# The fifth up-projection product as 64-row products on both row halves of TensorE

**Profile.** The page is one execution under the profiler, slowest core; times in us unless marked ns, Lnnn a source line. Parts: engine busy times, 40 slices in busy tenths (PEclk is TensorE's granted clock), DMA queues, the critical chain, the costliest instruction groups (busy, mean ns, idle before and its releaser), DMA issues.

```text
span 1176.2 us, 34828 instructions
## 1 busy us (share of the span) xinstructions
PE 1106.2 (94%) x11426; PEld 1000.5 (85%) x11426; DVE 859.7 (73%) x1757; ACT 544.0 (46%) x973; POOL 674.3 (57%) x494
## 2 busy tenths in 40 slices
PE   5665898999999999999999999999999999999995
PEld 2332598999999999999999999999999999999995
DVE  6899698796979969697896969889696643333331
ACT  6854434545353453635445363444534333333332
POOL 1035467485775848567584866758576573434343
PEclk9787899999999999999999999999999999999998
DMA  9998357554565546555554555555553565444322
GB/s 307 282 322 234 105 89 117 65 128 68 85 116 80 123 61 131 76 86 112 77 124 72 92 106 88 116 73 109 86 80 65 82 140 64 63 52 52 46 28 22
DMA packets 213452, 124.20 MB, mean 106 GB/s; under 512 B 144663, under 2 KB 205615, under 8 KB 211630
## 3 DMA queue, kind: packets, MB, share of 16 engines
q0 software_dynamic: 45024, 46.59, 27.6%
q1 hardware_dynamic: 168270, 75.39, 27.2%
HBM read 38.85 MB, written 59.63 MB: 84 GB/s over the span
## 4 chain that ended last, share of the span: by engine, by line
DVE 48%; PE 41%; ACT 5%; issue 4%; DVEq 1%; DMA 0%; POOL 0%; SPq 0%; PEldq 0%; ACTq 0%
DVE hidden L879 11%; DVE prod L650 10%; DVE late L815 9%; PE psum L1096 6%; PE psum L1098 6%; PE psum L1099 6%; PE psum L1082 4%; PE psum L1081 4%; PE psum L1080 4%; PE psum L1079 4%; PE psum L1078 4%; PE psum L1016 2%; PE psum L1037 2%; DVE late L650 1%; ACT hidden L506 1%
## 5 line engine op out<-in xcount | busy, mean ns | idle before, releaser
L401 POOL DMA_INDIRECT out_rows<-late,xg x238 | 392.4, 1649 | 345.3 <-ACT late L520 209.3
L879 DVE SCALAR_TENSOR_TENSOR hidden<-psum,hidden 128x512 f16<-128x512 f32 x476 | 325.9, 688 | 256.2 <-ACT hidden L506 253.6
L506 ACT ACTIVATE hidden<-psum 128x512 f16<-128x512 f32 x476 | 283.9, 597 | 486.5 <-PE psum L1082 475.7
L1096 PE MATMUL psum<-w2s,hidden 128*128 x1904 | 468.4, 246 | 0.9 <-DVE hidden L879 0.4
L1098 PE MATMUL psum<-w2s,hidden 128*128 x1904 | 468.4, 246 | 0.0
L1099 PE MATMUL psum<-w2s,hidden 128*128 x1904 | 468.3, 246 | 0.0
L1078 PE MATMUL psum<-st,w1s 128*128 128x256 f16 x832 | 226.8, 273 | 0.7 <-DMA st<-sorted_rows 0.7
L1080 PE MATMUL psum<-st,w1s 128*128 128x256 f16 x832 | 226.8, 273 | 0.0
L1081 PE MATMUL psum<-st,w1s 128*128 128x256 f16 x832 | 226.8, 273 | 0.0
L1082 PE MATMUL psum<-st,w1s 128*128 128x256 f16 x832 | 226.8, 273 | 0.0
L1079 PE MATMUL psum<-st,w1s 128*128 128x256 f16 x832 | 226.8, 273 | 0.0
(11 more groups left out here) (177 smaller groups left out, 1167.6 us busy)
## 6 DMA issues: line engine op xcount, KB each, us to landing
xb<-in_x SPq DMA_DIRECT2D x12, 1344.0 KB
out_rows<-zeros SPq DMA_DIRECT2D x19, 576.0 KB, 8.7
st<-sorted_rows SPq DMA_TRANSPOSE x312
st<-in_moe_w SPq DMA_DIRECT2D x5, 768.0 KB, 9.7
out_rows<-late,xg POOLq DMA_INDIRECT x238
wb<-in_weight_gen SPq DMA_DIRECT2D x14, 224.0 KB
w2s<-in_moe_w SPq DMA_DIRECT2D x3, 768.0 KB, 12.8
xg<-sorted_rows SPq DMA_DIRECT2D x119, 10.0 KB, 2.3
```

What stands on the lines that cost most here:

```text
L401: pool.indirect_dma_start(out=out, out_offset=bass.IndirectOffsetOnAxis(ap=xg[:, t % XB, s, E:E + 1].bitcast(I32), axis=0), in_=yo[t % NB] ...
L506: act.activation(hh[:, 2 * q:2 * q + 2, :].rearrange("p j t -> p (j t)"), psH[q][:, :], ACT.Relu).then_inc(hh_ready, 1)
L879: v.scalar_tensor_tensor(hl[:, hq, :].rearrange("p j t -> p (j t)"), psH[q][:, :], 0.0, hh[:, hq, :].rearrange("p j t -> p (j t)"), ALU.ma ...
L1096: nc.tensor.matmul(o, hh[:, j, hs], hi, start=(j == 0 and first), stop=False, skip_group_check=True)
```

**Old kernel.**

- median of three runs: 1179.14 us (1178.24 to 1179.82)
- profiled execution: 1178.08 us, span 1176.2 us
- TensorE busy: 1106.2 us, 94% of the span
- TensorE weight load busy: 1000.5 us, 85%
- VectorE busy: 859.7 us, 73%
- ScalarE busy: 544.0 us, 46%
- GpSimd busy: 674.3 us, 57%
- hidden, low half (line 879, VectorE): x476, mean 688 ns
- hidden, high half (line 506, ScalarE): x476, mean 597 ns
- one up product (lines 1078 to 1082): mean 273 ns, pipelined
- one down product (lines 1096 to 1099): mean 246 ns, pipelined

**Reference program.**

```python
w = exp(weight_gen - max); w = w / (sum(w) + 1e-9)        # [B, S, H=8, K=7]
out = einsum('bshk,bskhg->bshg', w, x_unfolded)           # B, S, D = 4, 3584, 192
x = out.reshape(14336, 192)
noisy = x @ w_gate + log1p(exp(x @ w_noise)) * noise      # [N, E=8]
for each row: top 2 experts, softmax of their two logits
for e in range(8):
    h = relu(x[mask] @ w1[e])                             # 192 -> 1024
    out[mask] += weight * (h @ w2[e])                     # 1024 -> 192
```

**Patch.** The fifth product keeps only its 64 rows with the high halves of the input; the term of low weights times low input goes. It is done no longer per block in `up`, but for the whole tile in `up_pairs`: the blocks of banks 0 and 1 on partitions 0 to 63, and beside each of them a block of banks 2 and 3 on partitions 64 to 127. The group closes banks 0 and 1 (which have their four other products by then) and opens banks 2 and 3, so it waits until all four banks of the tile before are read. The operands for the upper half are copied there by ScalarE once per tile (`upper_operands`). The down products come one slot later, and `low_hidden`, `high_hidden` and `output_rows` move with them.

```diff
+            def upper_operands(t):
+
+                act.wait_ge(x_tile[t % XB], (t // XB + 1) * (3 * 16))
+                o = act.value_load(off[0:1, t:t + 1], min_val=0, max_val=(E - 1) * F) * (W1E // F)
+                act.activation(xB[t % 2][DB:P, :], xT[t % XB][0:DB, 1, :], ACT.Copy).then_inc(upper_ready, 1)
+                act.activation(w1x[t % 2][DB:P, :, :].rearrange("p j f -> p (j f)"),
+                               w1s[DB:P, bass.ds(o + (3 * F + F // 2), F // 2)], ACT.Copy).then_inc(upper_ready, 1)
...
+            act.wait_ge(table_ready, 3)
+            upper_operands(0)
             high_hidden(0, 0)
-            high_hidden(0, 1)
             x_squares(ALONE)
             for t in range(TILES):
                 for q in range(PAIRS):
-                    if q < 2:
-                        high_hidden(t, q + 2)
+                    if q == 1 and t:
+                        output_rows(t - 1)
+                    if q < 3:
+                        high_hidden(t, q + 1)
                     elif t + 1 < TILES:
-                        high_hidden(t + 1, q - 2)
+                        high_hidden(t + 1, 0)
+                    if q == 1 and t + 1 < TILES:
+                        upper_operands(t + 1)
                     beside(ALONE + t // TPC, t % TPC * PAIRS + q)
-                    if q == PAIRS - 1:
-                        output_rows(t)
+            output_rows(TILES - 1)
...
             low_hidden(0, 0)
-            low_hidden(0, 1)
             for t in range(TILES):
                 if t % TPC == 0 and t // TPC <= SHARED:
                     routing = route(ALONE - 1 + t // TPC)
                 for q in range(PAIRS):
                     slot += 1
-                    if q < 2:
-                        low_hidden(t, q + 2)
+                    if q < 3:
+                        low_hidden(t, q + 1)
                     elif t + 1 < TILES:
-                        low_hidden(t + 1, q - 2)
+                        low_hidden(t + 1, 0)
                     if q == 1:
                         gates(t)
                     beside()
...
                     o = psH[q][:, jj * T:(jj + 1) * T]
                     col = lambda kind: w1s[:, bass.ds(o1 + (kind * F + j * P), P)]
                     xa, xbx, xc = (xT[t % XB][:, b, :] for b in range(3))
-                    nc.tensor.matmul(o, col(0), xa, start=True, stop=False)
-                    nc.tensor.matmul(o, col(0), xc, start=False, stop=False)
-                    nc.tensor.matmul(o, col(1), xa, start=False, stop=False)
-                    nc.tensor.matmul(o, col(2), xbx, start=False, stop=False)
-                    last = nc.tensor.matmul(o, col(3), xbx, start=False, stop=True)
-                last.then_inc(h_done, 1)
+                    nc.tensor.matmul(o, col(0), xa, start=q < 2 and jj == 0, stop=False, skip_group_check=True)
+                    nc.tensor.matmul(o, col(0), xc, start=False, stop=False, skip_group_check=True)
+                    nc.tensor.matmul(o, col(1), xa, start=False, stop=False, skip_group_check=True)
+                    last = nc.tensor.matmul(o, col(2), xbx, start=False, stop=q >= 2, skip_group_check=True)
+                if q >= 2:
+                    last.then_inc(h_done, 1)
+
+            def up_pairs(t, o1):
+
+                if t:
+                    pe.wait_ge(hl_ready, t * PAIRS)
+                pe.wait_ge(upper_ready, (t + 1) * 2)
+                for q in range(2):
+                    for jj in range(2):
+                        j = 2 * q + jj
+                        low = nc.tensor.matmul(psH[q][:, jj * T:(jj + 1) * T], w1s[0:DB, bass.ds(o1 + (3 * F + j * P), P)],
+                                               xT[t % XB][0:DB, 1, :], start=False, stop=True, skip_group_check=True)
+                        nc.tensor.matmul(psH[q + 2][:, jj * T:(jj + 1) * T], w1x[t % 2][DB:P, j, :],
+                                         xB[t % 2][DB:P, :], start=jj == 0, stop=False, skip_group_check=True)
+                    low.then_inc(h_done, 1)
 
             def down(t, q, o2, halves=range(TH)):
 
@@ -1102,7 +1132,7 @@
 
             def down_last(t, o2):
 
-                for q, s in ((1, 0), (2, 0), (0, 1), (3, 0), (1, 1), (2, 1), (3, 1)):
+                for q, s in ((0, 0), (1, 0), (0, 1), (2, 0), (3, 0), (1, 1), (2, 1), (3, 1)):
                     down(t, q, o2, (s,))
 
             def offsets(t):
@@ -1183,6 +1213,7 @@
             logits(2, 1, 2)
             transpose_group(2, 3, 2)
             up(0, 1, at[0])
+            up_pairs(0, at[0])
             logits(2, 2, 2)
             logits(2, 3, 2)
             for t in range(TILES):
@@ -1195,17 +1226,21 @@
                             pe.wait_ge(x_tile[(t + 1) % XB], ((t + 1) // XB + 1) * (3 * 16))
                             at = offsets(t + 1)
                         up(t + 1, q - 2, at[0])
+                        if q == 3:
+                            up_pairs(t + 1, at[0])
                     beside(ALONE + t // TPC, t % TPC * PAIRS + q)
-                    if q == 0 and t >= 2:
-
+                    if q == 0:
+                        if t:
+                            down(t - 1, PAIRS - 1, last2)
+                    elif t < TILES - 1:
+                        if q == 1 and t >= 2:
+
+                            pe.wait_ge(yo_ready, (t - 1) * TH)
+                        down(t, q - 1, o2)
+                    elif q == 1:
                         pe.wait_ge(yo_ready, (t - 1) * TH)
-                    if t < TILES - 1:
-                        down(t, q, o2)
-                    elif q == 0:
-                        down(t, q, o2, (0,))
-                    elif q == 1:
                         down_last(t, o2)
-
+                last2 = o2
 
 
 _INS = ["x", "weight_gen", "moe_w_gate", "moe_w_noise", "moe_noise", "moe_w1", "moe_w2"]
```

More of the change, by code:

```diff
@@ L189, in build @@
         xg = sb("xg", [P, XB, TH, WORDS - D], F32)
-        rows_st = st2s[:, 3 * held:3 * held + C * WORDS].rearrange("p (c w) -> p c w", c=C)
+        rows_st = st2s[:, 2 * held:2 * held + C * WORDS].rearrange("p (c w) -> p c w", c=C)
+        used = 2 * held + C * WORDS
+        w1x = [st2s[:, used + i * 2 * P:used + (i + 1) * 2 * P].bitcast(F16).rearrange("p (j f) -> p j f", j=JF // 2)
+               for i in range(2)]
+        xB = [st2s[:, used + 4 * P:used + 4 * P + T // 2].bitcast(F16),
+              st1[0][:, :, :].rearrange("p k f -> p (k f)")[:, 5 * held:5 * held + T // 2].bitcast(F16)]
         rows_late = late[:, 0:C * WORDS].rearrange("p (c w) -> p c w", c=C)
@@ L228, in build @@
         x_tile, rows_loaded = ([sem(f"{n}{i}") for i in range(XB)] for n in ("x_tile", "rows_loaded"))
-        (h_done, hh_ready, hl_ready, y_done, gates_ready, yo_ready, added, tile_added) = (
+        (h_done, hh_ready, hl_ready, y_done, gates_ready, yo_ready, added, tile_added, upper_ready) = (
             sem(n) for n in ("h_done hh_ready hl_ready y_done gates_ready yo_ready added "
-                             "tile_added").split())
+                             "tile_added upper_ready").split())
         x_p = x.rearrange("b s d -> (b s) d").rearrange("(p c) d -> p (c d)", p=P)
```

**Effect.** Change in run time: +4.3%.

The kernel got slower: 1229.25 us (median of four runs, 1228.83 to 1230.54) against 1179.34 us before (four runs too), ratio 1.0426, 95% interval 1.0408 to 1.0445. That is 50 us more, where 22 us less was forecast (its sum gave 23), and outside the range of 1138 to 1181 us.

A forecast was written before the change was run, and what follows sets the result against it. TensorE was taken to bound the whole stretch of tiles; 14 us saved in the eleven shared groups and 9 us in the last 31 tiles gave 1179 - 23 = 1156 us. Predicted: 1157 us, range 1138 to 1181.

The forecast's parts named there:

- the two halves run in the time of one: In each tile's products on different row halves: two take the time of one, so 0.43 us of a tile goes.
- The emptying of the array: At the switch between whole array and halves, twice per tile: up to 0.16 us, 0.13 us per tile as likeliest.
- the tiles at the end: In the last 31 tiles, with VectorE at 101 of 260 us: 31 x 0.30 = 9 us saved.
- the one on VectorE: In the eleven shared groups: TensorE's lead of some 2 us hides VectorE's slower slots, despite the new wait; 14 us saved.
- ScalarE's copies fit beside its work: On ScalarE, in every tile: two new copies, about 1 us per tile, fit beside 143.20 of 300 us busy.
- halves that do not overlap: Rival for slower, chance 0.18: halves do not overlap and two drains come on top, 39 us, 1218 us.

**Why the prediction was wrong.**

The main cause of the slowdown is the new wait for all four banks once per tile, together with the late closing of two of them. It made a chain from one paired group to the next: group, high and low halves of banks 0 and 1, output rows and high half of bank 2 on ScalarE, VectorE's side work, low halves of banks 2 and 3, next group. Where VectorE has side work this chain is longer than TensorE's tile, most of all in the second tile of each group of eight, which took 12.4 us instead of 8.3. With the order and the copies kept but the group taken apart again, the kernel took 1186.77 us; with the same whole products put into the group it took 1260.33 us. That is 74 us for the group itself. The halves give 31 us of it back. TensorE's waits for a low half ahead of a group came to 35.5 us between 300 and 900 us, where the kernel before had none.

- That the two halves run in the time of one was right: starts 0.00 to 0.01 us apart, 0.11 us from pair to pair, and with whole products in their place the kernel was 31 us slower.
- The emptying of the array was put at 0.13 us per tile, though the same text had up to 0.16 us twice, and measured 2 x 0.09 = 0.18 us. That a switch drains the engine, as the Trainium skill says in TensorEngine Tiling (Array Packing), section Tiling Modes, agrees with these 0.09 us. A tile without side work saves 0.22 us (8.10 against 8.32), not 0.30, and the tiles at the end 6.5 us instead of 9, of which 2.2 us are lost again behind the last tile's first product, likely because its down products come a slot later; the sum had no term for that. These terms were mis-sized, and they are small.
- The step that failed was the one on VectorE: that TensorE hides VectorE's slower slots by running ahead some 2 us, and that the new wait leaves that as it is. It forecast 14 us saved in the eleven shared groups; they lost 55 us (10 x 5.2 + 3.5). The lead was a lead of single banks. The group ended it: VectorE could take nothing of a tile before the group had closed banks 0 and 1, and TensorE could not pass the next group before VectorE had read bank 3. In slot 3 VectorE waited for the group before it did its side work, so the side work of three slots stood in the chain. With the side products and sums over a quarter of the columns the kernel took 1183.85 us, 45 us less.
- That ScalarE's copies fit beside its work was argued from its busy share, and a share says nothing of a chain. Without the copies 13 us came back. With the output rows moved from the head of slot 1 to slot 2, at equal work, 27 us came back; with the high and low halves of banks 0 and 1 moved together into slot 0 as well, 44 us.
- Not foreseen at all: behind a wait of 2.5 to 2.7 us the granted clock fell from 2.4 to 1.2 GHz for 3.4 us, in nine of ten groups, which is up to 1.7 us more for each. With the wait filled by sixteen products of zeros the clock stayed and the kernel took 1218.11 us, 11 us less.

The prediction gave slower a chance of 0.18, but only for halves that do not overlap, which their starts and the run with whole products refute; it had no rival in which the new wait costs the time. What the change can give was also overrated, as far as the versions tried show. With both of these moves, GpSimd's scattering a tile earlier, the routing's second step a slot later and the mixing two slots later and denser, the kernel took 1174.89 us, 0.36% below the kernel before, and most of that comes from the tiles without side work: they save 6.3 us, of which the longer end of the kernel takes 3.6, while an average shared group took 69.4 us against 69.6. That VectorE's work, busy 254 of 300 us in the kernel before, sets the pace of the shared groups is likely, as each new layout only moved the wait; no version with both moves and less work on VectorE was run, so it is not shown.

The split of the 74 us between the late closing of banks 0 and 1 and the wait for bank 3 is open; the two were not taken apart. So is the share of the group's wait for the copies in the 74 us. Why the clock fell after nine of ten waits of 2.5 to 2.7 us in the kernel after, and after only one of ten waits of 2.3 to 2.8 us with the output rows later, is open too.

**What to carry to other kernels.**

A barrier added once per tile has to be priced by the longest chain from one instance to the next through all engines, in their program order, not by busy shares or by the slack that each engine had before; count the side operations that stand inside it. Work that an engine does for others (output rows, copies) goes behind the operations that the next barrier waits for. Here the saving on the busiest engine was seen only in the tiles where that engine alone was the limit, 31 of 119.

**What the runs showed of the hardware.**

- Two 64-row products on different row halves and into different banks start within 0.01 us of each other, 256 columns per 0.11 us each. The Trainium skill, TensorE: Matmul & The Clock Gate, section Part 3: Packing small matmuls — row/col tiling, gives about 4 ns between the starts of products on different tiles of the array, measured there with 32-row ones; the trace agrees within its 0.01 us.
- Switching between whole products and 64-row ones cost some 0.09 us each way (starts 0.20 us apart instead of 0.11).
- In the second tile of nine of ten groups, where TensorE had been idle for 2.5 to 2.7 us (2.8 to 3.0 us from start to start), the granted clock fell to 1.2 GHz for 3.4 us. It fell 0.6 to 1.4 us after the work was back (601.69 after 600.86), so that its cost shows in the products behind the wait and not in the wait. With the wait filled, so that 0.9 to 1.1 us of it was left idle, it fell behind none of these waits.
- The length of the wait alone does not tell whether the clock falls. With the output rows in slot 2, both early banks in slot 0 and the scattering a tile earlier it fell in eight of ten groups around waits of only 1.9 to 2.2 us. With the output rows moved alone it fell in one of ten around waits of 2.3 to 2.8 us. With both moves but the scattering as it was, one wait of 3.3 us was followed by no fall.
